# A three-part float32 kernel: identity products moved between TensorE's waits, and the first eighth of wh made ahead of the rest

**Trace summary.** One profiled execution on the slowest core, in us unless ns is written; L12 is line 12 of the kernel. 1 busy time (PEld: TensorE's weight loads), 2 busy tenths in 40 slices (PEclk: granted clock), 3 DMA queues, 4 the chain that ended last, 5 costly groups with the idle time before them and its releaser, 6 DMA issues.

```text
span 476.4 us, 12214 instructions
## 1 busy us (share of the span) xinstructions
PE 432.9 (91%) x5151; PEld 324.0 (68%) x5151; DVE 261.7 (55%) x502; ACT 199.6 (42%) x365; POOL 2.8 (1%) x14
## 2 busy tenths in 40 slices
PE   2687788878999859999799999999999999999996
PEld 2555565656633327888588888888888888888885
DVE  2367777867521058886644464446444644464443
ACT  2256464646221137555334444444444444444441
POOL 2000000000000000000000000000000000000000
PEclk9899999999999887999999999999999999999999
DMA  7889999999889990000200020002000200020002
GB/s 290 310 335 418 419 417 418 419 420 429 354 329 422 422 410 6 2 1 1 89 0 1 0 89 0 0 0 88 0 0 0 88 0 0 0 87 2 0 1 88
DMA packets 13508, 75.71 MB, mean 159 GB/s; under 512 B 2224, under 2 KB 2224, under 8 KB 9392
## 3 DMA queue, kind: packets, MB, share of 16 engines
q1 hardware_dynamic: 13488, 75.44, 39.1%
HBM read 69.14 MB, written 6.29 MB: 158 GB/s over the span
## 4 chain that ended last, share of the span: by engine, by line
PE 79%; DMA 12%; DVE 4%; issue 3%; ACT 2%; SPq 0%; DVEq 0%; ACTq 0%
PE bank L961 19%; PE bank L962 19%; PE bank L963 19%; DMA v_win<-in_v 7%; PE bank L952 5%; DMA ring<-in_w_in 4%; PE bank L886 3%; PE bank L726 3%; PE bank L709 2%; PE bank L740 2%; PE bank L718 2%; PE bank L910 2%; PE bank L834 1%; DMA qkT<-in_qk 1%; PE bank L771 1%
## 5 line engine op out<-in xcount | busy, mean ns | idle before, releaser
L961 PE MATMUL bank<-wo_hi,g_hi 128*128 128x512 f32 x384 | 152.4, 397 | 3.3 <-DVE y_out L664 2.5
L962 PE MATMUL bank<-wo_lo,g_hi 128*128 128x512 f32 x384 | 151.8, 395 | 0.0
L963 PE MATMUL bank<-wo_hi,g_lo 128*128 128x512 f32 x384 | 150.7, 393 | 0.0
L648 DVE TENSOR_TENSOR sqr<-relu 128x512 f32<-128x512 f32 x96 | 66.4, 692 | 107.6 <-ACT relu L408 107.3
L408 ACT ACTIVATE relu<-bank 128x512 f32<-128x512 f32 x96 | 57.4, 598 | 159.2 <-PE bank L952 155.4
L961 PEld LDWEIGHTS bank<-wo_hi,g_hi 128*128 128x128 f32 x384 | 72.6, 189 | 21.5 <-DVE y_out L664 3.2
L963 PEld LDWEIGHTS bank<-wo_hi,g_lo 128*128 128x128 f32 x384 | 72.7, 189 | 16.7
L962 PEld LDWEIGHTS bank<-wo_lo,g_hi 128*128 128x128 f32 x384 | 72.7, 189 | 16.2
L652 DVE TENSOR_TENSOR g_lo<-sqr,g_hi 128x512 fp32r<-128x512 f32 x96 | 66.6, 693 | 4.1
L411 ACT ACTIVATE g_hi<-relu 128x512 fp32r<-128x512 f32 x96 | 61.0, 635 | 3.1
L952 PE MATMUL bank<-comb,wh 128*128 (+1 forms) x96 | 39.3, 412 | 2.7 <-DVE wh L631 2.5
(11 more groups left out here) (110 smaller groups left out, 300.3 us busy)
## 6 DMA issues: line engine op xcount, KB each, us to landing
ring<-in_w SPq DMA_DIRECT2D x16, 1024.0 KB, 10.9
qkT<-in_qk SPq DMA_DIRECT2D x16, 876.0 KB, 8.6
v_win<-in_v SPq DMA_DIRECT2D x16, 780.0 KB, 10.7
ring<-in_w SPq DMA_DIRECT2D x5, 2048.0 KB, 13.5
w_first<-in_w SPq DMA_DIRECT2D x3, 2048.0 KB, 13.3
out<-y_out SPq DMA_DIRECT2D x24, 256.0 KB, 2.1
ring<-in_w_out SPq DMA_DIRECT2D x4, 1024.0 KB, 19.9
ring<-in_w_in SPq DMA_DIRECT2D x4, 1024.0 KB, 14.8
```

What stands on the lines that cost most here:

```text
L648: nc.vector.tensor_tensor(sqr[:, f % 2], relu[:, f % 2], relu[:, f % 2], ALU.mult).then_inc(sqr_ready, 1)
L961: nc.tensor.matmul(bank[t][:], g_hi[:, f % 4, cols], wo_hi[:, f], start=(f == 0), stop=False)
L962: nc.tensor.matmul(bank[t][:], g_hi[:, f % 4, cols], wo_lo[:, f], start=False, stop=False)
L963: last = nc.tensor.matmul(bank[t][:], g_lo[:, f % 4, cols], wo_hi[:, f], start=False, stop=(f == KF - 1))
```

**Starting point.**

| what | value |
|---|---|
| median of 3 runs | 477.08 us (475.95 to 477.8) |
| profiled execution, its own time | 478.18 us |
| profiled execution, span of the trace | 476.4 us |
| TensorE busy | 432.9 us (91%) |
| VectorE busy | 261.7 us (55%) |
| ScalarE busy | 199.6 us (42%) |
| HBM read, written | 69.14 MB, 6.29 MB |
| granted TensorE clock, mean | 0.981 |
| share of the chain of waits: output products (L961 to L963) | 57% |
| share of the chain of waits: DMA | 12% |

**Reference program.**

```
x = attention(q, k, v, mem_k, mem_v)             # 3072 tokens x 512
logits = x @ phi                                  # 32 slots
slot_input = softmax over tokens(logits).T @ x
slot_out[e] = relu(slot_input[e] @ w1[e]) @ w2[e] # 4 slots of each expert
y = softmax over slots(logits) @ slot_out
g = s * relu(y @ w_in) ** 2 + b
out = g @ w_out                                   # 3072 x 512
```

**Patch.** It halves most of the identity products in the attention's tail, puts others before the last `down`, between the pieces of the `w_in` product, and before and after the first two hidden products. It also cuts the first group of `wh` into two pieces of 256 columns. Of each piece ScalarE now makes the high part from the bank and its copy from the result, and VectorE's subtraction waits for the first of these alone, where it waited for both.

```diff
+        WH_PIECES = [(0, 0, 256), (0, 256, 256)] + [(g, 0, 512) for g in range(1, 4)]
...
-            def wh_high(g):
-
-                if g == 0:
+            def wh_high(k):
+
+                g, first, count = WH_PIECES[k]
+                if k == 0:
                     act.wait_ge(wh_made, 1)
-                for i in range(2):
-                    nc.scalar.activation(wh[2 * i * SLOTS:(2 * i + 1) * SLOTS, g * 512:(g + 1) * 512],
-                                         bank[6][g * SLOTS:(g + 1) * SLOTS, :], ACT.Copy).then_inc(wh_hi, 1)
+                if k == 1:
+                    act.wait_ge(wh_lo, 1)
+                cols = slice(g * 512 + first, g * 512 + first + count)
+                nc.scalar.activation(wh[0:SLOTS, cols], bank[6][g * SLOTS:(g + 1) * SLOTS, first:first + count], ACT.Copy
+                                     ).then_inc(wh_hi, 1)
+                act.wait_ge(wh_hi, 2 * k + 1)
+                nc.scalar.activation(wh[2 * SLOTS:3 * SLOTS, cols], wh[0:SLOTS, cols].bitcast(F32), ACT.Copy
+                                     ).then_inc(wh_hi, 1)
...
+            wh_high(0)
             for f in range(KF):
                 if f < 4:
-                    wh_high(f)
+                    wh_high(f + 1)
...
-            def wh_low(g):
+            def wh_low(k):
...
-                dve.wait_ge(wh_hi, 2 * g + 2)
-                nc.vector.tensor_tensor(wh[SLOTS:2 * SLOTS, cols], bank[6][g * SLOTS:(g + 1) * SLOTS, :],
+                dve.wait_ge(wh_hi, 2 * k + 1)
+                nc.vector.tensor_tensor(wh[SLOTS:2 * SLOTS, cols], bank[6][g * SLOTS:(g + 1) * SLOTS, first:first + count],
                                         wh[0:SLOTS, cols].bitcast(F32), ALU.subtract).then_inc(wh_lo, 1)
...
+            wh_low(0)
             for f in range(KF):
                 if f < 4:
-                    wh_low(f)
+                    wh_low(f + 1)
...
-            idle(SB[1], 8)
+            idle(SB[1], 4)
             x_transposes(UNITS - 1, 1, None)
-            idle(SB[1], 3)
+            idle(SB[1], 2)
             router_logits(UNITS - 1, B - 1, HP - 1)
-            idle(SB[1], 4)
+            idle(SB[1], 2)
...
-            idle(SB[1], 2)
+            idle(SB[1], 1)
             router_tokens(B - 1)
...
             for i in range(1, EXP // 2):
+                if i == EXP // 2 - 1:
+                    idle(1, 4)
                 down(i)
                 down_transposes(i - 1)
             down_transposes(EXP // 2 - 1)
...
+            idle(3, 1)
             pe.wait_ge(eoutT_ready, EXP // 2)
             for f in range(FK):
+                if f > 0:
+                    idle(3, 2)
                 pe.wait_ge(wi_loaded[f], 16)
...
-                            pe.wait_ge(wh_lo, (f + 2) // 4 * 2 + 2)
+                            pe.wait_ge(wh_lo, (f + 2) // 4 * 2 + 4)
+                            pe.wait_ge(wh_hi, (f + 2) // 4 * 2 + 4)
...
+            idle(7, 5)
             pe.wait_ge(wh_lo, 2)
+            pe.wait_ge(wh_hi, 2)
             pe.wait_ge(comb_lo, 2 * B + 2)
             hidden(0, 0, 0)
             hidden(1, 0, 1)
+            idle(7, 10)
             last_layer(0, True, False)
```

More of the change, by code:

```diff
@@ L622, in _ @@
                                       ).then_inc(eoutT_ready, 1)
-            def wh_low(g):
-                cols = slice(g * 512, (g + 1) * 512)
-                dve.wait_ge(wh_hi, 2 * g + 2)
-                nc.vector.tensor_tensor(wh[SLOTS:2 * SLOTS, cols], bank[6][g * SLOTS:(g + 1) * SLOTS, :],
+            def wh_low(k):
+                g, first, count = WH_PIECES[k]
+                cols = slice(g * 512 + first, g * 512 + first + count)
+                dve.wait_ge(wh_hi, 2 * k + 1)
+                nc.vector.tensor_tensor(wh[SLOTS:2 * SLOTS, cols], bank[6][g * SLOTS:(g + 1) * SLOTS, first:first + count],
                                         wh[0:SLOTS, cols].bitcast(F32), ALU.subtract).then_inc(wh_lo, 1)
-                dve.wait_ge(wh_lo, 2 * g + 1)
+                dve.wait_ge(wh_lo, 2 * k + 1)
                 nc.vector.tensor_copy(wh[3 * SLOTS:P, cols], wh[SLOTS:2 * SLOTS, cols].bitcast(F32)
```

**Predicted.** TensorE's output stream was taken as the bound, so its start and starting clock set the time: 0.9 + 1.3 - 0.3 + 2.5 + 0.4 = 4.8 us saved, so 472.3 us; predicted 472.4, range 470.8 to 475.6.

**After the run.** Change in run time: -0.72%.

The changed kernel takes 473.88 us (median of 20 runs, 471.13 to 478.49) against 477.65 us before (20 runs, 474.04 to 479.63). The ratio is 0.9928, with a 95% interval of 0.991 to 0.9946, which is 3.4 us less (2.6 to 4.3). The ratio leaves out one run of the changed kernel that counts as slow (478.49 us); the medians of all 20 differ by 3.8 us. The forecast was 472.4 us with a range of 470.8 to 475.6.

What follows compares the result with a forecast made beforehand.

Steps and rivals of the forecast that it cites:

- the largest term: At the last layer's start: identity products hold the clock, so the first 12 output products take half as long, saving 2.5 us.
- The attention's tail: Before the last transposes: half as many identity instructions end near 117.9, saving about 0.9 us, which passes through queued DMAs.
- The split of `wh`: Before the first hidden product: 256 columns and a wait for one copy alone take 1.1 us instead of 2.4, saving 1.3.
- The two small terms: Around the hidden products: queued identity products give back about 0.3 us; the hidden product at held clock saves some 0.4.
- The step that failed: From about 187 us to the end: TensorE runs its output products almost without a gap, at full clock.
- The way to the other side: Wait for w_in: clock isn't held, 20 instructions take about 4.3 us instead of 2.1, time ends near 478.5 us.

**Why the prediction was right, and where its sum was too large.**

The measured 3.4 us less (ratio 0.9928, 0.991 to 0.9946; 477.65 to 473.88 us) lies inside the forecast range of 470.8 to 475.6 us. The sum had promised 4.8 us, more than the interval of the gain (2.6 to 4.3) allows, and a likeliest time of 472.4, 1.5 us below what came; 0.6 of these come from the kernel before itself, 477.08 us when the prediction was made and 477.65 now.

**By the timed runs both halves of the change made it faster.** With the shorter tail and the split of `wh` alone the kernel took 1.9 us less (0.6 to 3.1), with the identity products in the later waits alone 0.9 us less (0.05 to 1.7), together 2.8 of the 3.4. Which half is worth more, these intervals don't tell, and the tail and the split weren't timed apart.

**In the traces the largest term is TensorE's clock at the start of the last layer. That the identity products hold it is shown; that it is worth 2.5 us of time is not.** Before the change TensorE waited 1.50 us for the last piece of `w_in` and 2.48 us for `wh`; the granted clock fell to 0.50 (1.2 GHz) in the second of these waits and came back about 184.8 us, so the first 12 output products took 5.25 us. The lines give window, length, busy time and instructions of each engine, and third from the end the granted clock:

```profile
174.00:175.00 1.00, 0.09 (x4) 0.00 (x0) 0.00 (x0) 0.82 (x2) 0.00 (x0) 0.80 1.04 434
175.00:176.00 1.00, 0.00 (x0) 0.00 (x0) 0.62 (x1) 0.35 (x1) 0.00 (x0) 0.50 1.00 418
...
184.00:185.00 1.00, 1.00 (x4) 0.81 (x3) 0.97 (x2) 0.88 (x2) 0.00 (x0) 0.58 0.00 0
```

With identity products in those waits the clock stayed at 1.00 (2.4 GHz) and the same products took 2.73 us: 2.5 us less. Without these identity products, but with all the rest of the change, the clock was at 0.50 again and the products took 4.87 us. Put alone into the kernel before, they held the clock there too, and the products took 2.72 us. The Trainium skill, "TensorE: Matmul & The Clock Gate", Part 1, says that the array's clock is set by how busy TensorE has been just before; the traces agree with it, since the same instructions run at 0.50 behind empty waits and at 1.00 behind filled ones.

**The attention's tail came out as forecast.** 8 instead of 16 identity instructions ahead of the last transposes were said to save 0.9 us, because the data was ready at 117.48 and the transposes began at 118.74. From the tail's first identity instruction to the first up product it took 10.87 us instead of 11.77, in every kernel with the short tail, and from there to the last w_in product 44.2 to 44.5 us with or without it. The 0.9 us go through the queued transfers whole.

**The split of `wh` came out as forecast.** From the last w_in product to the first hidden product: 2.33 us instead of 3.54, 1.2 less, where 1.3 was said. One 256-column copy (0.37), the subtraction (0.41) and its copy (0.29) stand in the path where two 512-column copies (1.19 together), a subtraction and a copy stood.

**The two small terms cancelled, as nearly forecast.** The identity instructions behind the second hidden product were said to give back 0.3 us, and the hidden product at full clock to win 0.4. The first output product starts 3.03 us after the first hidden product instead of 2.99: the 20 instructions last 2.39 us inside a wait that VectorE and ScalarE set.

**The step that failed is the first one, that from about 187 us on TensorE runs its output products almost without a gap and at full clock.** After the first block it waits 2.5 us for VectorE to empty its banks. The profile before already shows this wait, but there the clock stayed at 1.00 behind it:

```profile
L961 PE MATMUL bank<-wo_hi,g_hi 128*128 128x512 f32 x384 | 152.4, 397 | 3.3 <-DVE y_out L664 2.5
```

```profile
231.00:234.40 3.40, 0.88 (x4) 0.70 (x5) 3.37 (x6) 1.23 (x2) 0.00 (x0) 1.00 0.00 0
234.40:237.70 3.30, 3.29 (x15) 2.35 (x14) 3.23 (x6) 0.81 (x2) 0.00 (x0) 1.00 0.85 318
```

In the profile after it fell, from 226.0 to at least 229.3 us, so that the time from the end of the first 12 output products to the end of the span was 292.72 us instead of 291.59, 1.1 more. With identity products in this wait too the clock stayed up and that stretch took 291.56 us. In the traces, then, the terms give 0.9 + 0.14 + 1.2 + 2.5 less and 0.04 + 1.1 more, 3.6 us in all, near the timed 3.4.

That sum isn't the whole story. The fall after the first block isn't made by the change alone: it showed in one of two profiles of the kernel before, in both of the changed one, and in neither of the two kernels that have one part of the change and leave this wait empty. Whether the change makes it more frequent can't be told from so few. And preventing it won nothing that could be timed (473.48 us, a ratio of 0.9932 with a half-width of 0.0024, against 0.9928 without), though a gain of 1.1 us would still fit in the intervals. Counted without it on either side, the traces give 4.7 us from the tail on, which is above the interval of the timed gain. The kernel with the late identity products alone is short as well: 2.7 us by the trace, 0.9 timed (1.7 at most), while without them trace (1.8) and time (1.9) agree. So the nearness of 3.6 and 3.4 is in part luck. That the identity products fail to hold the clock in many executions is unlikely: the mean granted clock of an execution, taken as the median over the runs, is 0.977 before, 0.990 with them alone, 0.989 in the changed kernel, and 0.980 with the change but without them. What remains, 1 us or more, stays open; only one or two executions of each kernel were traced, and not typical ones: the first of the changed kernel was the shortest of its 20, the one with the identity products alone the shortest of its 12. Besides, the attention ahead of the tail, untouched by the change, ended anywhere from 112.9 to 116.9 us in them.

**The way to the other side didn't come about.** It said that the clock falls in the wait for w_in in spite of the identity products, that the 20 instructions then take 4.3 us and hold up the output products, and that the kernel ends near 478.5 us. In all four traces that have these 20 instructions they took 2.39 us at a clock of 1.00.

**What to carry to other kernels.**

Where a wait stands ahead of a long stretch of products, look at the granted clock behind it: the wait's price is its length plus half the time that the products then spend at the lower level, here, in the traces, 2.5 us of output products behind waits of 1.5 and 2.5 us. Filler products are free as long as they end before the wait does (2.39 us in a 3 us wait), and cost their full length where they don't (16 instructions where 8 would have done held the transposes back by 0.9 us). And compare stage by stage from the first changed instruction on: here an untouched stage moved the profiled span by 3.5 us, as much as the whole gain. Then time each part alone as well: what the stages of one trace gave as 2.7 us was 0.9 us, 1.7 at most, over 12 runs.

**What the runs showed of the hardware that was not expected.**

The same wait of 2.54 us after the first block stood empty in six traces: twice in the kernel before, twice in the changed one, and once in each kernel with one half of the change. A fall of the clock followed in three of them, and of the two traces of the kernel before in one and not in the other. The Trainium skill, "TensorE: Matmul & The Clock Gate", says in Part 1 that what decides isn't started anew with the kernel, so that the moment of a change differs between executions; the traces agree as far as so few can.

A clock that stays up in most of the kernel doesn't show as time in proportion: with the identity products in the later waits alone, the median of the mean granted clock rose from 0.977 to 0.990, 1.3%, and the time fell by 0.2% (0.4% at most). Some of the slow stretches before lay under transfers: in the first profile of the kernel before the clock fell for about 3.4 us in the last down product, which took 5.34 us where it takes 3.64 in the profile after, and behind it TensorE still waited 1.50 us for the last piece of w_in. From the first up product to the last w_in product that profile took 44.41 us, the second profile of the same kernel, with 3.64 us for this down product, 44.32.

```profile
160.56 5.34 PE L910 MATMUL bank<-ring,hidT 128*32 128x512 f32 x32 [1.75 <-issue]
```

```profile
161.00:164.40 3.40, 3.40 (x20) 1.09 (x16) 0.00 (x0) 0.00 (x0) 0.00 (x0) 0.51 1.01 422
```
